# Attention with recurrent gates: the gate chain by chunk, output gates by tile, constant products ahead of the loop

## The diff under test

The gate chain works on one chunk of 128 positions. For chunk 0 it stands before the loop, fed by a load of its own; for chunk c + 1 its pieces stand between the units of chunk c, on VectorE (two scans), GpSimd (five subtractions), ScalarE (three casts, a copy and an exponential) and TensorE (two transposes). The output gates are loaded and worked out tile by tile inside the loop, as 0.5 + 0.5 tanh(x / 2) in two ScalarE operations in place of one sigmoid. TensorE gets constant bfloat16 products, 128x128 by 512 columns: 9 before the loop, 2 and 4 in its first two steps. Zeroing moves between engines, and the routing's constants move into the last chunk.

```diff
-            sp.dma_start(gate[:, :, :].rearrange("p g t -> p (g t)"), a["gates"]).then_inc(in_gate, 16)
+            gates = a["gates"].rearrange("p (g t) -> p g t", t=S)
+            sp.dma_start(gate[:, :, 0:P], gates[:, :, 0:P]).then_inc(in_first, 16)
             tile_load(0, 0, True)
-            sp.dma_start(wg[:, :, :, :].rearrange("p g j e -> p (g j e)"), a["w_gates"]).then_inc(in_wg, 16)
-            for b in range(1, B):
-                tile_load(0, b, True)
+            sp.dma_start(gate[:, :, P:], gates[:, :, P:]).then_inc(in_gate, 16)
+            for b in range(B):
+                if b:
+                    tile_load(0, b, True)
+                gate_load(0, b)
+                if b == 0:
+                    sp.dma_start(wg[:, :, :, :].rearrange("p g j e -> p (g j e)"), a["w_gates"]).then_inc(in_wg, 16)
             with sp.Fori(1, NC) as c:
                 for b in range(B):
                     tile_load(c, b, False)
+                    sp.wait_ge(gate_o, c * B - B + b + 1)
+                    gate_load(c, b)
                     keep_x(c - 1, b)
...
             def step(c, k, last):          # GpSimd
+                if k == 1 and not last:
+                    decay_steps(c + 1)
                 if not (last and k + 3 >= UPC):
                     col_mask(c, k + 3)
                 if not (last and k + 2 >= UPC):
                     weighted_values(c, k + 2)
+                if k == 1 and not last:
+                    pool.wait_ge(gates_T, c + 1)
+                    column_half(c + 1)
+                if k == 2 and not last:
+                    columns(c + 1)
+                if k in (3, 4) and not last:
+                    part_rest(c + 1, k - 3)
+                if k == 1 and last:
+                    routing_constants(nc, sh)
...
+            def output_gates(c, b):        # ScalarE
+                i = c * B + b
+                act.wait_ge(in_o[b], c * 16 + 16)
+                x = X[:, bass.ds(i + 1, 1), :].rearrange("p i n -> p (i n)")
+                nc.scalar.activation(x, x, ACT.Tanh, scale=0.5).then_inc(gate_half, 1)
+                act.wait_ge(gate_half, i + 1)
+                nc.scalar.activation(x, x, ACT.Copy, bias=0.5, scale=0.5).then_inc(gate_o, 1)
             def step(c, k, last):
...
+                if k in (2, 3, 4) and not last:
+                    gate_part(c + 1, k - 2)
+                if k == 4 and not last:
+                    gate_columns(c + 1)
+                if k % 2 and not (last and k == UPC - 1):
+                    output_gates(*((c + 1, 0) if k == UPC - 1 else (c, (k + 1) // 2)))
-            for c in range(NC):
-                act.wait_ge(in_o[c], 16)
-                for b in range(B):
-                    x = X[:, c * B + b + 1, 0:DM]
-                    nc.scalar.activation(x, x, ACT.Sigmoid).then_inc(gate_o, 1)
...
             def step(c, k, last):          # VectorE
                 if not (last and k + 2 >= UPC):
                     log_weights(c, k + 2)
+                if k == 2 and last:
+                    routing_codes(nc, dve, sh)
+                if k == 0 and not last:
+                    decay_max(c + 1)
...
+                if k == 1 and not last:
+                    dve.wait_ge(gates_T, c + 1)
+                    dve.wait_ge(rest_done, 2 * c + 2)
+                    decay_sums(c + 1)
...
+            def busy(n):                   # TensorE
+                for _ in range(n):
+                    nc.tensor.matmul(p_O[1][:, :], sh.ones_b[:, :], sh.ones_b[:, :].unsqueeze(1).to_broadcast([P, HU, P]),
+                                     start=True, stop=True)
             def step(c, k, last):
                 if not (last and k + 2 >= UPC):
                     decay_rows(c, k + 2)
+                if k == 4 and not last:
+                    pe.wait_ge(eG_done, c + 1)
+                    gate_transposes(c + 1)
                 if not (last and k + 1 >= UPC) and k + 1 >= 0:
                     scores(c, k + 1)
+                if k < 0:
+                    busy(6 + 2 * k)
...
+            busy(9)
+            pe.wait_ge(dg, 3)
+            gate_transposes(0)
```

More of the change, by code:

```diff
@@ L97, in routing_codes @@
     V.tensor_tensor(sh.code_t[:, :], sh.ident[:, 0:NE], sh.pow4[:, :], ALU.mult)
-    for g in range(2):
-        V.tensor_scalar(sh.prefix[:, g, NT:], sh.slot_col[:, 0:1].to_broadcast([P, 2]), 0.5, None, ALU.mult)
     d()
@@ L105, in routing_codes, with routing_ends @@
     V.scalar_tensor_tensor(sh.code_p[:, :], sh.code_p[:, :], 0.0, sh.code_p[:, :], ALU.is_equal, ALU.add)
+def routing_ends(nc, act, sh):
+    act.wait_ge(sh.lists_made, 6 + NE)
+    for g in range(2):
+        nc.scalar.activation(sh.prefix[:, g, NT:], sh.slot_col[:, 0:1].to_broadcast([P, 2]), ACT.Copy, scale=0.5)
 def attention(nc, a, sh):
@@ L115, in attention @@
         bands = [slice(i * BH, (i + 1) * BH) for i in range(3)]
+        upto = [slice(0, (3 - i) * BH) for i in range(3)]
         gate = sb("gate", [3 * BH, 2, S])
         ig, fg = gate[:, 0, :], gate[:, 1, :]
-        m, lf, G, col, rm = (sb(x, [3 * BH, S]) for x in ("m", "lf", "G", "col", "rm"))
-        rest = [sb(f"rest{i}", [3 * BH, S]) for i in range(2)]
-        G_parts, part = sb("G_parts", [3 * BH, S], BF), sb("part", [3 * BH, S], BF)
+        m = sb("m", [3 * BH, S])
+        lf, G, col, ones = (sb(x, [3 * BH, P]) for x in ("lf", "G", "col", "ones"))
+        rest = [sb(f"rest{i}", [3 * BH, P]) for i in range(2)]
+        G_parts = sb("G_parts", [3 * BH, S], BF)
         pick_row = sb("pick_row", [3 * BH, BH], BF)
@@ L137, in attention @@
         xT = sb("xT", [P, 3, P])
-        p_G, p_S, p_O, p_L = bank[1:3], bank[3:5], bank[5:7], bank[7]
+        p_T, p_G, p_S, p_O, p_L = bank[0], bank[1:3], bank[3:5], bank[5:7], bank[7]
         halves = [slice(PW * j, PW * j + D) for j in range(2)]
-        in_gate, in_wg, consts, m_done, G_done, rest_done, col_done, parts_done, gates_T, colT_done, eG_done, pg, dg = (
-            sem(x) for x in ("in_gate", "in_wg", "consts", "m_done", "G_done", "rest_done", "col_done", "parts_done", "gates_T",
-                             "colT_done", "eG_done", "pg", "dg"))
+        in_gate, in_wg, consts, pg, dg, gate_half = (sem(x) for x in ("in_gate", "in_wg", "consts", "pg", "dg", "gate_half"))
+        in_first, lf_zero, act_carry = sem("in_first"), sem("lf_zero"), sem("act_carry")
+        half_zeroed = sem("half_zeroed")
+        m_done, sum_done, lf_done, G_done, part_done, rest_done, col_half, col_done, gates_T, colT_done, eG_done = (
+            sem(x) for x in ("m_done", "sum_done", "lf_done", "G_done", "part_done", "rest_done", "col_half", "col_done", "gates_T",
+                             "colT_done", "eG_done"))
         in_qk, in_v = ([sem(f"in_{n}{b}") for b in range(B)] for n in ("qk", "v"))
-        in_o = [sem(f"in_o{c}") for c in range(NC)]
+        in_o = [sem(f"in_o{b}") for b in range(B)]
         gate_o, zeroed = sem("gate_o"), sem("zeroed")
@@ L157, in attention, with chunk, gate_load @@
         block = ctx.enter_context(nc.Block())
+        def chunk(n):
+            return bass.ds(n * P, P)
         @block.sync
         def _(sp):
+            def gate_load(c, b):
+                sp.dma_start(X[:, bass.ds(c * B + b + 1, 1), :].rearrange("p i n -> p (i n)"),
+                             a["o_gate"][bass.ds(c * P, P), b * DM:(b + 1) * DM]).then_inc(in_o[b], 16)
             def tile_load(c, b, first):
@@ L205, in _ @@
                 pool.sem_inc(x, LEAD)
-            nc.gpsimd.memset(rm[:, :], 1.0).then_inc(pg, 1)
+            nc.gpsimd.memset(qD[PW:, :, :, 0, :], 0.0).then_inc(zeroed, 1)
+            pool.wait_ge(zeroed, 1)
+            nc.gpsimd.memset(ones[:, :], 1.0).then_inc(pg, 1)
             nc.gpsimd.memset(mask[:, :], 0.0).then_inc(pg, 1)
             pool.wait_ge(pg, 2)
-            nc.gpsimd.memset(rm[:, :].rearrange("p (c t) -> p c t", t=P)[:, :, 0:1], 0.0).then_inc(consts, 1)
-            pool.wait_ge(consts, 1)
@@ L212, in _ @@
[L212 to L217, removed]
             nc.gpsimd.affine_select(out=mask[:, :], in_=mask[:, :], pattern=[[1, P]], compare_op=ALU.is_ge,
@@ L220, in _ @@
                                     fill=NEG, base=0, channel_multiplier=-1).then_inc(pg, 1)
[L221 to L228, removed]
@@ L229, in _, with decay_steps @@
-            for i, band in enumerate(bands):
-                if i:
[L231 to L235, removed]
+            nc.gpsimd.memset(v[:, :, :, D:V1], 1.0).then_inc(consts, 1)
+            def decay_steps(n):
+                before = m[:, bass.ds(n * P - 1, P)]
+                pool.wait_ge(m_done, n + 1)
+                pool.wait_ge(G_done, n)
+                pool.sem_inc(pool_carry, 1)
+                nc.gpsimd.tensor_tensor(lf[:, :], fg[:, chunk(n)], before, ALU.add).then_inc(sum_done, 1)
+                pool.wait_ge(sum_done, n + 1)
+                pool.sem_inc(pool_carry, 1)
```

(120 more changed lines are left out.)

## What the kernel has to compute

```python
m_new = np.maximum(f_gate[:, :, t] + m, i_gate[:, :, t])
f_stab = np.exp(f_gate[:, :, t] + m - m_new)
i_stab = np.exp(i_gate[:, :, t] - m_new)
C = f_stab[..., None, None] * C + i_stab[..., None, None] * np.einsum('bhd,bhe->bhde', vt, kt)
n = f_stab[..., None] * n + i_stab[..., None] * kt
h_tilde = np.einsum('bhde,bhe->bhd', C, qt)
nq = np.einsum('bhd,bhd->bh', n, qt)[:, :, None]
denom = np.maximum(np.abs(nq), 1.0)
o = 1.0 / (1.0 + np.exp(-o_gate[:, :, t]))
y[:, :, t] = o * h_tilde / denom
...
x = _moe_ref(x=x, **moe_kwargs)
return _moe2_ref(x=x, **moe2_kwargs)
```

## Baseline

| | |
|---|---|
| median of three runs | 804.56 us (803.02, 804.56, 812.31) |
| the profiled execution's own time | 811.06 us |
| its span | 809.4 us |
| granted TensorE clock, mean of the span | 0.956 |
| busy share of the span | PE 88%, PEld 78%, DVE 68%, POOL 42%, ACT 36% |
| first matmul of the loop (L454) | begins at 24.92 us |
| last copy of logits in the attention (L412) | begins at 207.83 us |

### Its profile

How to read it: one execution, slowest core, us unless ns; L and a number is a source line. 1 busy time by engine, 2 the same in 40 slices (tenths; PEclk the granted TensorE clock), 3 DMA queues, 4 the chain that set the end, 5 groups by cost and what they waited for, 6 DMA issues and landing times. The chain is left out here.

```text
span 809.4 us, 16421 instructions
## 1 busy us (share of the span) xinstructions
PE 708.8 (88%) x4855; PEld 630.1 (78%) x4855; DVE 549.8 (68%) x1666; ACT 293.2 (36%) x743; POOL 340.5 (42%) x484
## 2 busy tenths in 40 slices
PE   0799999999435899888898999997999999999996
PEld 0699999999324786675777878884989899899996
DVE  5569899998677767787888756564636366455652
ACT  4322222222013443250525446361524255345440
POOL 7568887787003322050605246253234134240441
PEclk9999999999557989999999999999999999999999
DMA  8856766661642423230343361454663334451610
GB/s 274 177 157 185 192 180 191 194 190 36 206 132 62 153 80 95 79 120 10 118 149 112 95 189 54 152 160 145 208 184 114 121 104 166 151 163 59 202 35 19
DMA packets 99639, 109.56 MB, mean 135 GB/s; under 512 B 39053, under 2 KB 83726, under 8 KB 99568
## 3 DMA queue, kind: packets, MB, share of 16 engines
q1 hardware_dynamic: 88384, 84.27, 36.0%
q0 software_dynamic: 4080, 12.61, 4.8%
q10 hardware_dynamic: 7104, 11.80, 4.4%
HBM read 89.45 MB, written 20.02 MB: 135 GB/s over the span
## 5 line engine op out<-in xcount | busy, mean ns | idle before, releaser
L566 POOL TENSOR_TENSOR parts_w2l<-all_w,parts_w2h 128x320 fp32r<-128x320 f32 x128 | 111.8, 899 | 277.1 <-ACT parts_w2h L553 276.7
L640 DVE SCALAR_TENSOR_TENSOR l_hl<-bank,l_hh 128x384 fp32r<-128x384 f32 (+1 forms) x138 | 78.0, 566 | 94.5 <-ACT l_hh L636 93.9
L636 ACT ACTIVATE l_hh<-bank 128x384 fp32r<-128x384 f32 (+1 forms) x138 | 68.8, 499 | 132.5 <-PE bank L607 128.6
L603 PE MATMUL bank<-l_xh,parts_w1h 128*128 128x384 f32 x256 | 89.9, 351 | 10.9 <-DVE l_hl L640 9.7
L604 PE MATMUL bank<-l_xl,parts_w1h 128*128 128x384 f32 x256 | 86.7, 339 | 0.0
L605 PE MATMUL bank<-l_xh,parts_w1l 128*128 128x384 f32 x256 | 86.7, 338 | 0.0
L560 DVE TENSOR_TENSOR parts_w1l<-all_w,parts_w1h 128x384 fp32r<-128x384 f32 x128 | 78.0, 641 | 1.0 <-ACT parts_w1h L546 0.6
L627 PE MATMUL bank<-parts_w2h,l_hh 128*128 128x320 f32 x232 | 74.4, 321 | 1.0 <-DVE l_hl L640 0.8
L1434 PE MATMUL bank<-parts_w2h,l_hh 128*128 128x320 f32 x192 | 68.9, 359 | 3.4 <-issue 1.9
L629 PE MATMUL bank<-parts_w2h,l_hl 128*128 128x320 f32 x232 | 71.6, 309 | 0.0
L628 PE MATMUL bank<-parts_w2l,l_hh 128*128 128x320 f32 x232 | 71.5, 308 | 0.0
(11 more groups left out here) (269 smaller groups left out, 1688.6 us busy)
## 6 DMA issues: line engine op xcount, KB each, us to landing
all_w<-in_moe_w SPq DMA_DIRECT2D x16, 1024.0 KB, 5.6
all_w<-in_moe_w SPq DMA_DIRECT2D x10, 1280.0 KB, 6.5
all_w<-in_moe_w SPq DMA_DIRECT2D x32, 256.0 KB, 6.4
all_w<-in_moe_w ACTq DMA_DIRECT2D x6, 1280.0 KB, 7.3
att_kT<-in_kT SPq DMA_DIRECT2D x24, 256.0 KB, 2.8
att_qD<-in_qT SPq DMA_DIRECT2D x48, 128.0 KB, 3.1
att_qT<-in_qT SPq DMA_DIRECT2D x24, 256.0 KB, 3.2
rows<-parts_pad SPq DMA_DIRECT2D x8, 483.0 KB, 7.0
```

What stands on the lines that cost most here:

```text
L566: ops.tensor_tensor(sh.w2l[:, r, p, :], sh.w2[:, p, :], sh.w2h[:, r, p, :].bitcast(FP), ALU.subtract).then_inc(sh.w2_low, 1)
L603: T.matmul(dst, sh.w1h[:, r, k, f], xh[:, k, :], start=k == 0, stop=False)
L636: return nc.scalar.activation(hh, src, ACT.Relu)
L640: return nc.vector.scalar_tensor_tensor(hl, src, 0.0, hh.bitcast(FP), ALU.max, ALU.subtract)
```

## Forecast, written ahead of the run

TensorE was taken to bound the kernel, waiting for the gate chain, then without a gap in a loop with VectorE and GpSimd nearly full. 804.6 - 14.5 - 8 + 1 + 4 + 0.5 = 787.6 us; predicted 787.5, between 779 and 797 us.

## Timing with the edit

The edit cost 3.8% of the run time.

The change makes the kernel slower: 833.78 us median of 10 runs against 804.22 us for the kernel before, a ratio of 1.0384 with a 95% interval of 1.0346 to 1.0421.

What follows compares the result with a forecast made beforehand.

Steps and rivals of the forecast that it cites:

- The shorter start: Before the loop: gates and scans for one chunk bring the first decay rows to about 10.5 us, 14.5 us off.
- The faster first units: First units of the loop: constant products raise TensorE's rate, 8 us off, less 1 us for the products.
- The step that failed: Inside the loop: the chain's pieces on VectorE, TensorE and GpSimd add 0.8 us for each of five chunks, 4 us.
- The way to the other side: In the loop: new GpSimd and VectorE pieces stall some 5 us a chunk, early clock stays low; 815 us; slower 0.04.

## Looking back

### Why the prediction was wrong

The kernel became 3.8% slower (ratio 1.0384, 1.0346 to 1.0421) where 787.5 us, some 2% faster, was forecast. The main cause is the gate chain inside the loop. With it left out there, and all else of the change in place, the attention ended at 184.25 us; with it at 238.14 us; in the kernel before at 207.83 us. Part of these 53.9 us is work and waiting at full clock. The larger part, some 43 us by estimate (96 us in which two units took 12.8 us in place of 7.0 us), is TensorE's granted clock, which fell to 0.50 for 96 us of the attention. Of these, 68 us begin within 0.5 us of the end of an idle stretch of 1.75 or 2.49 us, 7 us begin 5 us behind one, and 21 us have none ahead of them.

- **The shorter start.** Forecast: the first decay rows 14.5 us earlier, from 24.92 us to about 10.5 us. Measured: 8.74 us, 16.2 us earlier. The gates were there at 5.1 us, the two scans took 0.42 us each. This held, a little small.
- **The faster first units.** Forecast: 8 us from constant products that raise TensorE's rate, less 1 us for the products. With the chain out of the loop the attention ended 23.6 us earlier than before; less the 16.2 us of the start, 7.4 us are left, nearly all in the first five units (18.9 us from the first decay rows to the sixth unit's scores, against 26.1 us before). The amount was met, but that the products earn it is not shown. In the changed kernel TensorE came to the full rate at about 13 us with the products and without them. With three GpSimd operations added to the kernel before, which has no such products, the score matmuls were at the full rate from 32 us (1.08 us), where before they took 2.02 us at 40.70 us. So the long slow start that the 8 us were read from differs between executions, and the amount may be luck. Without the products the changed kernel took 840.07 us, 6 us more, with runs that overlap.
- **The step that failed: 0.8 us a chunk, 4 us in all, for the chain's pieces in the loop.** It was worked out from the busy shares of three engines (19.85, 18.71 and 16.20 us of 20) and the lengths of the new operations. Measured: 53.9 us to the attention's end, more than ten times that. Two things were missed.
  - *Order.* In a chunk's second unit GpSimd does three operations of the chain, 0.45 us each, ahead of or between the ones that the unit needs. They close the pauses between its operations. A VectorE operation of four elements then lasts 2.08 us in place of 0.17 us and ends with GpSimd's third; behind it come reciprocal, scaling and gating, and TensorE waits up to 2.49 us for the result. A mean share of 81% on GpSimd says nothing of this. With the three cut to one column the same VectorE operation took 0.70 us, no wait for xs in the loop was over 1.31 us, and the attention ended at 204.28 us with 31 us of low clock; so the three are much of the cost, and the other 20 us go with what was left of the chain in the loop. The Trainium skill, page "SBUF — State Buffer", section "Who interferes with whom", says that the pair of ports which VectorE shares with GpSimd is an exclusive lock, and that a VectorE instruction with two inputs in SBUF contends with a GpSimd instruction that reads SBUF. The traces agree in kind, as the VectorE operation reads two such inputs, and more than one operation is waited for: the 2.08 us span the rest of one GpSimd operation and three whole ones.
  - *The clock.* The idle stretches sum to 7 us. Behind those of 1.75 us at 23.7 us and of 2.49 us at 101.3 us the granted clock was 0.50 within about 0.6 us, and stayed there for 41 and 27 us, in which two units took 12.8 us in place of 7.0 us although TensorE had no pause. That these waits of TensorE bring most of the low clock was tried from two sides. With ten constant products in the place of the wait, and nothing taken away, 7 us of low clock were left of 96, and the kernel took 812.92 us in place of 833.78 us. With the three GpSimd operations alone added to the kernel before, TensorE idled 1.36 to 1.55 us in each of five chunks, the clock fell behind three of these stretches, and the kernel took 817.59 us against 802.74 us for 7 us of added GpSimd work. Idleness is not the whole rule: with the three operations cut to one column two stretches of 1.3 us had no fall behind them, and all four falls inside the loop came without one. The Trainium skill, page "TensorE: Matmul & The Clock Gate", section "What's actually happening", says that the throttled state is the default and that activity releases it. The traces agree in kind: the first score matmuls of the loop took 2.02 us before and 1.94 us in the changed kernel, behind nine constant products, and 1.08 us later. They also show the half rate going on under a full TensorE, from 26 to 67 us in the changed kernel.
- **The way to the other side.** The prediction named a stall of the full loop, 5 us a chunk, with a clock that stays low in the first units, at 815 us. The stall was the right place; the clock went wrong later, from 26 us on, and for four times as long as the slow start before. The chance of 0.04 for slower was far too small.

What the waits cost apart from the clock: with them filled, so that the clock held but for 7 us, the attention ended at 204.27 us against 184.25 us without the chain. Of these 20 us, 10.8 are six sets of ten products (1.8 us each at the full rate) and 2.6 the idle stretches left ahead of the transposes (0.33 us and three of 0.75 us). The 7 us of low clock cost some 3 us, an estimate by the two paces above. The remaining 3 to 4 us lie in other units beside the chain's pieces, up to 0.34 us longer than without the chain.

Open: eight falls inside the loop have no idle stretch of over 0.4 us ahead of them: one in the changed kernel (at 176 us), four in the kernel where the three GpSimd operations had one column, two in the one without constant products and the one in the kernel with the wait filled. Six of them come about 5 us after the start of the chain's first scan on VectorE, which lasts 1.0 to 1.3 us there; but behind four other such scans of 1.29 to 1.31 us, two in the one-column kernel and two in the filled one, the clock stayed at 1.00. Whether that scan is their cause was not tried. With the whole chain out of the loop there was no fall inside it.

### What to carry to other kernels

Work that is moved from a prologue into a full loop is priced by the place where it is put: follow the producer chain of the next thing that TensorE waits for, and count the pauses that the new operations close, not the mean busy share. A stall of 2 us on TensorE is not worth 2 us; look at the granted clock behind it, since here two idle stretches, 4.2 us together, were followed by 68 us at half the clock. If such a wait can't be removed, constant products in its place are a cheap test of whether the clock is the loss.

### What the runs showed of the hardware

- Idle stretches of 1.4 to 2.5 us on TensorE were enough to be followed by a granted clock of 0.50, for 7 to 41 us, in a stretch that was otherwise full of matmuls. Of five stretches of 1.36 to 1.55 us three were followed by a fall; two of 1.3 us and three of 0.75 us, the latter in the kernel with the wait filled, by none.
- The clock also fell without such a stretch: eight falls came behind 25 us or more with no idle stretch of over 0.4 us, one of them for 21 us. With the gate chain out of the loop none came in 165 us.
- A VectorE operation of four elements a partition lasted up to 2.3 us beside an unbroken run of GpSimd operations, and ended within 0.03 us of the end of one of them in two places (101.68 beside 101.66 us, and 102.72 beside 102.69 us).
- The granted clock is printed as 1.00 from the start of a span until its first recorded change: before, the score matmuls took 2.02 us at 40.70 us under a printed 1.00, and 1.08 us later. In the first microseconds the durations of equal matmuls tell the rate, and the clock's row does not.
